# First transform of the input in four 64x64 tiles of TensorE, by even and odd rows

### Which function is being tuned?

```python
def _attn_ref(x, v, pos_emb, w1, w2):
    B, S, D = x.shape                                # 1, 12480, 128
    h_mlp = np.maximum(pos_emb @ w1, 0.0) @ w2       # pos_emb: 12480 x 64
    window = np.exp(-0.01 * np.arange(S, dtype=np.float32))[:, None]
    h_filt = h_mlp * window
    u = x * v
    L = 2 * S
    Uf = np.fft.rfft(u, n=L, axis=1)
    Hf = np.fft.rfft(h_filt, n=L, axis=0)
    y = np.fft.irfft(Uf * Hf[None, :, :], n=L, axis=1)[:, :S, :]
    return (x * y).astype(np.float32)

def _moe_ref(x, w_in, w_out):                        # d_ff = 2048
    r = np.maximum(x @ w_in, 0.0)
    return (r * r) @ w_out
# _moe2_ref: the same with max(h,0) + alpha*min(h,0) in place of the square
```

### What does the change do?

The 98 rows of the input are reordered to 49 even ones on partitions 0 to 48 and 49 odd ones on partitions 64 to 112; the gap is filled with zeros, so operands have 113 partitions. Each "u" matmul becomes eight: for each of two blocks, the real and the imaginary part and the even and odd rows, in the four 64x64 tiles of the array, each of 49 rows, 64 stationary columns and 49 moving columns. The even half lands in one bank, the odd half in another; ScalarE copies the odd half out to SBUF and DVE forms even + odd and even - odd. The "r" matmuls keep their form, on 113 partitions. Chunks run as four "r" and eight "u", four times over; loads of x and v come in pairs of chunks, and in two halves of rows.

```diff
+ROWS = 64 + HALF_R
+ROW_AT = np.concatenate([np.arange(HALF_R), 64 + np.arange(HALF_R)])
...
-    order = "u" + "ruuru" * 8 + "u" * 7
-    chunks = [(kind, order[:n].count(kind)) for n, kind in enumerate(order)]
+    order = ("r" * 4 + "u" * 8) * 4
+    chunks = [(kind, (order[:n].count(kind) + (FIRST_R if kind == "r" else 0)) % (R_CHUNKS if kind == "r" else U_CHUNKS))
+              for n, kind in enumerate(order)]
...
-        def load_chunk(j):
-            at = slice(CH * j, CH * (j + 1))
-            if j >= X_SLOTS:
-                sp.wait_ge(spec_done, place["u", j - X_SLOTS] + 1)
-            sp.dma_start(x_slots[:, j % X_SLOTS], ap["x_seq"][:, at, :]).then_inc(x_loaded[j % X_SLOTS], 16)
-            wait(sp, u_ready, j - V_SLOTS + 1)
-            sp.dma_start(v_slots[:, j % V_SLOTS], ap["v_seq"][:, at, :]).then_inc(v_loaded[j % V_SLOTS], 16)
+        def load_pair(i):
+            at, x, v = slice(2 * CH * i, 2 * CH * (i + 1)), i % (X_SLOTS // 2), i % (V_SLOTS // 2)
+            if 2 * i >= X_SLOTS:
+                sp.wait_ge(spec_done, place["u", 2 * i - X_SLOTS + 1] + 1)
+            for odd in range(2):
+                rows, own = slice(HALF_R * odd, HALF_R * (odd + 1)), slice(64 * odd, 64 * odd + HALF_R)
+                sp.dma_start(x_pairs[own, x], ap["x_seq"][rows, at, :]).then_inc(x_loaded[x], 16)
+            wait(sp, u_ready, 2 * i - V_SLOTS + 2)
+            for odd in range(2):
+                rows, own = slice(HALF_R * odd, HALF_R * (odd + 1)), slice(64 * odd, 64 * odd + HALF_R)
+                sp.dma_start(v_pairs[own, v], ap["v_seq"][rows, at, :]).then_inc(v_loaded[v], 16)
...
+        sp.wait_ge(slots_cleared, 2)
+        for i in range(U_CHUNKS // 2):
+            load_pair(i)
...
-                at = slice((8 * i + n) * R, (8 * i + n + 1) * R)
-                last = nc.tensor.matmul(two_banks(i % 4)[:R, n * P:(n + 1) * P], pos_sb[:, at], w1_sb,
+                at = slice((8 * i + n) * ROWS, (8 * i + n + 1) * ROWS)
+                last = nc.tensor.matmul(two_banks(i % 4)[:ROWS, n * P:(n + 1) * P], pos_sb[:, at], w1_sb,
...
-            for c in range(CH):
-                data = x_slots[:, j % X_SLOTS, c, :] if kind == "u" else h_sb[:, CH * j + c, :]
-                last = nc.tensor.matmul(two_banks(n % 3)[:, 256 * c:256 * c + 2 * R], data,
-                                        dft98_sb[:], start=True, stop=True)
+                for c in range(CH):
+                    for blk in range(NB):
+                        last = by_quarters(n, x_slots[:, j % X_SLOTS, c], c, blk)
+            else:
+                for c in range(CH):
+                    last = nc.tensor.matmul(two_banks(n % 3)[:, 256 * c:256 * c + 2 * R], h_sb[:, CH * j + c, :],
+                                            dft98_sb[:], start=True, stop=True)
             last.then_inc(spec_done, 1)
+
+        def by_quarters(n, data, c, blk):
+            first = HALF_R * (NB * c + blk)
+            for part in range(2):
+                for odd in range(2):
+                    rows = slice(64 * odd, 64 * odd + HALF_R)
+                    last = nc.tensor.matmul(ps[HALF[part], 2 * (n % 3) + odd, first:first + HALF_R],
+                                            data[rows, N1 * blk:N1 * (blk + 1)], dft98_sb[rows, R * part:R * part + HALF_R],
+                                            start=True, stop=True, tile_position=(64 * odd, N1 * part))
+            return last
...
+            kind, j = chunks[n]
             act.wait_ge(spec_done, n + 1)
-            for part in range(2):
-                src, dst = stage1_part(n, 0, part)
-                last = nc.scalar.copy(dst, src)
+            if kind == "r":
+                for part in range(2):
+                    src, dst = stage1_part(n, j, 0, part)
+                    last = nc.scalar.copy(dst, src)
+            else:
+                if j >= 2:
+                    act.wait_ge(copied_1, place["u", j - 2] + 1)
+                odd_half = ps[:, 2 * (n % 3) + 1, :8 * HALF_R]
+                last = nc.scalar.copy(odd_sb[:, j % 2], odd_half)
             last.then_inc(copied_0, 1)
...
+        def add_odd_rows(n, j):
+            even, odd = (m.rearrange("p (c b k) -> p k b c", c=CH, b=NB) for m in (
+                ps[:, 2 * (n % 3), :8 * HALF_R], odd_sb[:, j % 2]))
+            for band, op in enumerate((ALU.add, ALU.subtract)):
+                out = a_u_out[:, HALF_R * band:HALF_R * (band + 1), :, CH * j:CH * (j + 1)]
+                last = nc.vector.tensor_tensor(out, even, odd, op)
+            last.then_inc(copied_1, 1)
+
+        nc.vector.memset(x_slots[32:64], 0.0).then_inc(slots_cleared, 1)
+        nc.vector.memset(v_slots[32:64], 0.0).then_inc(slots_cleared, 1)
         for i in range(MLP_FILLS):
             window_fill(i)
         for n, (kind, j) in enumerate(chunks):
-            dve.wait_ge(spec_done, n + 1)
+            dve.wait_ge(copied_0, n + 1)
             if kind == "r":
-                dve.wait_ge(copied_0, n + 1)
                 add_shifted_block(n, j)
             else:
-                for part in range(2):
-                    src, dst = stage1_part(n, 1, part)
-                    last = nc.vector.tensor_copy(dst, src)
-                last.then_inc(copied_1, 1)
+                add_odd_rows(n, j)
...
+def spread_rows(m):
+    spread = np.zeros((ROWS, *m.shape[1:]), m.dtype)
+    spread[ROW_AT] = m[ROW_ORDER]
+    return spread
```

More of the change, by code:

```diff
@@ L536, in long_convolution @@
     w1_and_window, w2_sb = carve(2 * P), carve(2 * P)
-    w1_sb, window_sb = w1_and_window[:, :P], w1_and_window[:R, P:]
-    dft98_sb = carve(2 * R)[:R]
+    w1_sb, window_sb = w1_and_window[:, :P], w1_and_window[:ROWS, P:]
+    dft98_sb = carve(2 * R)[:ROWS]
     shared = taken[0]
     CH, X_SLOTS, V_SLOTS = 4, 8, 4
-    h_sb = carve(HID, P)[:R]
+    h_words = carve(HID, P)
+    h_sb = h_words[:ROWS]
     gt_words = gt[:].rearrange("p h b n w -> p (h b n w)")
-    x_slots = gt_words.rearrange("p (b c n) -> p b c n", b=X_SLOTS, c=CH)[:R]
-    v_slots = carve(V_SLOTS, CH, P)[:R]
+    x_slots = gt_words.rearrange("p (b c n) -> p b c n", b=X_SLOTS, c=CH)
+    v_slots = carve(V_SLOTS, CH, P)
+    x_pairs, v_pairs = (m.rearrange("p (a b) c n -> p a (b c) n", b=2) for m in (x_slots, v_slots))
     stage_1_end = taken[0]
-    pos_sb = a_u[:, :HID * R]
+    pos_sb = a_u[:, :HID * ROWS]
+    FIRST_R = 9
+    odd_sb = h_words.rearrange("p h n -> p (h n)")[:, FIRST_R * CH * P:FIRST_R * CH * P + 2 * 8 * HALF_R].rearrange(
+        "p (s w) -> p s w", s=2)
     taken[0] = shared
@@ L553, in long_convolution @@
     filt = carve(2, 2, 4 * P)
-    assert taken[0] <= shared + HID * P
+    assert taken[0] <= shared + FIRST_R * CH * P
     SUMS = 3
@@ L602, in long_convolution @@
     R_CHUNKS, U_CHUNKS = HID // CH, P // CH
-    order = "u" + "ruuru" * 8 + "u" * 7
-    chunks = [(kind, order[:n].count(kind)) for n, kind in enumerate(order)]
+    order = ("r" * 4 + "u" * 8) * 4
+    chunks = [(kind, (order[:n].count(kind) + (FIRST_R if kind == "r" else 0)) % (R_CHUNKS if kind == "r" else U_CHUNKS))
+              for n, kind in enumerate(order)]
     place = {chunk: n for n, chunk in enumerate(chunks)}
-    units_end = place["r", R_CHUNKS - 1] + 1
+    units_end = max(place["r", j] for j in range(R_CHUNKS)) + 1
     EARLY_UNITS, EARLY_FILTER = units_end + 2, units_end + 3
@@ L613, in long_convolution @@
     mlp_done, h_windowed = sem("mlp_done"), sem("h_windowed")
-    x_loaded = [sem(f"x_loaded{b}") for b in range(X_SLOTS)]
-    v_loaded = [sem(f"v_loaded{b}") for b in range(V_SLOTS)]
+    x_loaded = [sem(f"x_loaded{b}") for b in range(X_SLOTS // 2)]
+    v_loaded = [sem(f"v_loaded{b}") for b in range(V_SLOTS // 2)]
+    slots_cleared, odd_copied = sem("slots_cleared"), sem("odd_copied")
     u_ready, spec_done = sem("u_ready"), sem("spec_done")
@@ L718, in gate_free @@
             return -(-(RAWS * 512 + (n + 1) * S // GATES) // 512)
-        step = HID // POS * R
+        step = HID // POS * ROWS
         for i in range(POS):
@@ L723, in sync_program @@
             sp.dma_start(pos_sb[:, at], ap["pos_t"][:, at]).then_inc(pos_loaded[i], 16)
-        for j in range(U_CHUNKS):
-            load_chunk(j)
+        sp.wait_ge(slots_cleared, 2)
+        for i in range(U_CHUNKS // 2):
+            load_pair(i)
         sp.wait_ge(spec_done, units_end)
@@ L772, in gpsimd_program @@
         for j in range(U_CHUNKS):
[L773 to L776, removed]
+            x = x_slots[:ROWS, j % X_SLOTS]
+            if j % 2 == 0:
+                pool.wait_ge(x_loaded[j % X_SLOTS // 2], 32 * (j // X_SLOTS + 1))
+                pool.wait_ge(v_loaded[j % V_SLOTS // 2], 32 * (j // V_SLOTS + 1))
+            nc.gpsimd.tensor_tensor(x, x, v_slots[:ROWS, j % V_SLOTS], ALU.mult).then_inc(u_ready, 1)
         def add_products(k):
@@ L1014, in gate_half, with stage1_part @@
         nc.vector.tensor_tensor(x, y, x, ALU.mult).then_inc(gated, 1)
-    def stage1_part(n, blk, part):
```

(19 more changed lines are left out.)

### Where does the old version spend its time?

How to read it: one execution, slowest core, us unless ns; L and a number is a source line. 1 busy time by engine, 2 the same in 40 slices (tenths; PEclk the granted TensorE clock), 3 DMA queues, 4 the chain that set the end, 5 groups by cost and what they waited for, 6 DMA issues and landing times.

```text
span 1359.6 us, 20841 instructions
## 1 busy us (share of the span) xinstructions
PE 1351.2 (99%) x7391; PEld 1135.4 (84%) x7391; DVE 1125.2 (83%) x1409; ACT 1128.3 (83%) x1513; POOL 180.1 (13%) x200
## 2 busy tenths in 40 slices
PE   9999999999999999999999999999999999999999
PEld 8988888888888888888888888888888888888887
DVE  6889899568798879888888878887888878887888
ACT  3678888368888888888888888888888888888887
POOL 4547888310000000000000000000000000000000
PEclk9999999999999999999999999999999999999999
DMA  8548996620000000000000000000000000000000
GB/s 270 175 127 255 283 292 219 197 73 29 24 10 31 33 24 9 8 9 1 8 8 9 8 0 8 8 8 1 8 8 8 8 0 9 8 8 0 8 9 15
DMA packets 53551, 75.42 MB, mean 55 GB/s; under 512 B 5317, under 2 KB 37547, under 8 KB 53467
## 3 DMA queue, kind: packets, MB, share of 16 engines
q1 hardware_dynamic: 52299, 73.45, 17.0%
q10 hardware_dynamic: 1104, 0.73, 0.2%
q0 software_dynamic: 64, 0.07, 0.0%
HBM read 54.93 MB, written 19.23 MB: 55 GB/s over the span
## 4 chain that ended last, share of the span: by engine, by line
PE 95%; DVE 2%; ACT 1%; DMA 1%; issue 1%; POOL 0%; SPq 0%; ACTq 0%; DVEq 0%
PE ps L215 13%; PE ps L230 13%; PE ps L216 13%; PE ps L217 13%; PE ps L231 13%; PE ps L232 13%; PE ps L843 5%; PE ps L882 4%; PE ps L858 3%; PE ps L935 3%; PE ps L866 2%; PE ps L851 1%; PE ps L826 1%; DVE stage L431 0%; DVE g_lo L445 0%
## 5 line engine op out<-in xcount | busy, mean ns | idle before, releaser
L445 DVE TENSOR_TENSOR g_lo<-stage,g_hi 128x1024 fp32r<-128x1024 f32 (+2 forms) x196 | 234.8, 1198 | 150.1 <-ACT g_hi L340 149.5
L230 PE MATMUL ps<-g_hi,w_hi 128*128 128x512 f32 (+2 forms) x800 | 308.9, 386 | 1.1 <-DVE x_lo L421 0.7
L215 PE MATMUL ps<-x_hi,w_hi 128*128 128x512 f32 (+2 forms) x800 | 309.9, 387 | 0.0
L216 PE MATMUL ps<-x_hi,w_lo 128*128 128x512 f32 (+2 forms) x800 | 307.3, 384 | 0.0
L217 PE MATMUL ps<-x_lo,w_hi 128*128 128x512 f32 (+2 forms) x800 | 307.2, 384 | 0.0
L231 PE MATMUL ps<-g_hi,w_lo 128*128 128x512 f32 (+2 forms) x800 | 307.1, 384 | 0.0
L232 PE MATMUL ps<-g_lo,w_hi 128*128 128x512 f32 (+2 forms) x800 | 307.1, 384 | 0.0
L350 ACT ACTIVATE relu<-ps 128x1024 f32<-128x1024 f32 (+2 forms) x200 | 201.6, 1008 | 95.4 <-PE ps L217 93.0
L431 DVE SCALAR_TENSOR_TENSOR stage<-stage,alpha_sb 128x512 f32<-128x512 f32 (+2 forms) x400 | 276.5, 733 | 0.3
L383 ACT ACTIVATE stage<-ps,sign_sb 128x512 f32<-128x512 f32 (+2 forms) x400 | 250.8, 673 | 1.3 <-PE ps L217 0.3
L480 DVE TENSOR_TENSOR g_lo<-g,g_hi 128x1024 fp32r<-128x1024 f32 (+2 forms) x200 | 239.3, 1197 | 12.4 <-ACT g_hi L371 12.2
(11 more groups left out here) (71 smaller groups left out, 1277.6 us busy)
## 6 DMA issues: line engine op xcount, KB each, us to landing
g_dram<-work SPq DMA_DIRECT2D x48, 256.0 KB, 3.8
work<-dft_back SPq DMA_DIRECT2D x66, 128.0 KB, 3.8
gt<-g_dram SPq DMA_DIRECT2D x10, 784.0 KB
gt<-x_seq SPq DMA_DIRECT2D x32, 196.0 KB
work<-v_seq SPq DMA_DIRECT2D x32, 196.0 KB
work<-dft_forward SPq DMA_DIRECT2D x49, 128.0 KB, 3.7
x<-x_gate SPq DMA_DIRECT2D x16, 390.0 KB, 4.8
out_t<-x SPq DMA_DIRECT2D x23, 256.0 KB, 2.0
```

Source lines behind the costliest of these rows:

```text
L215: nc.tensor.matmul(into[:, c, :t], w_hi[k][:, at], x_hi[layer][:, :t], start=True, stop=False)
L216: nc.tensor.matmul(into[:, c, :t], w_lo[k][:, at], x_hi[layer][:, :t], start=False, stop=False)
L230: nc.tensor.matmul(acc[layer][:, :t], w_hi[k][:, at], hi[:, c], start=first, stop=False)
L445: nc.vector.tensor_tensor(lo[:, :, :t], g2[at][:, :, :t], hi[:, :, :t].bitcast(FP32), ALU.subtract).then_inc(g2_lo_ready, 1)
```

### How long did it take before?

| what | before |
|---|---|
| time, median of 3 runs | 1364.1 us (1361.94 to 1364.37) |
| the profiled execution: its time, its span | 1361.73 us, 1359.6 us |
| PE busy over the span | 1351.2 us (99%) |
| DVE, ACT, POOL busy over the span | 1125.2, 1128.3, 180.1 us |
| granted TensorE clock | 1.00 in all windows read |
| 15 to 85 us: first to last chunk of the first transform | PE busy 9.7 to 10.0 us of each 10 |

### What did the forecast say?

The prediction took TensorE to bound the kernel where the change acts. It added 16 us for u chunks, about 1.4 at the start and 0.5 at the end: 1364 + 18 = 1382 us, range 1366 to 1394 us.

### What happened to the run time?

The edit cost 2.6% of the run time.

The changed kernel takes 1397.9 us (median of 4, 1397.4 to 1402.3) against 1364.2 us: 33.7 us more between the medians; the ratio is 1.0258, 95% interval 1.0234 to 1.0281, so it is 2.6% slower. The profiled execution is the slowest of the four, 1402.33 us with a span of 1400.3 us, so its stretches can add up to a few us more than those of the median.

A forecast was written before the change was run, and what follows sets the result against it.

The forecast's parts named there:

- TensorE sets the pace before the change: First transform: TensorE runs chunks back to back, 336 instructions in 57.3 us, 1.37 us for a chunk of eight.
- A small instruction costs 0.029 us, since two more row tiles do not lift the change of weights: TensorE, u chunks: 64 small instructions at 0.029 us, priced from the inverse transform's fold, make 1.87 us in place of 1.37.
- the 16 us more: TensorE, u chunks: 1.87 us in place of 1.37, times 32, adds 16 us.
- TensorE's time is the sum of its instructions: Changed stage: u chunks at 1.87 us, r chunks at 1.37 to 1.44 us, plus 1.4 and 0.5 us at the ends.
- DVE's two operations cost 0.57 to 0.60 us each, as the copies did: DVE, u chunks: two operations of 392 columns, estimated from copies at 0.57 to 0.60 us each, leave its work about the same.
- the claim that DVE does not set the pace: Changed stage: DVE's work stays about the same and ScalarE's on a u chunk halves, so neither sets the pace.
- the way to the other side that the prediction named: Weights load behind computing row tiles; TensorE under 1.2 us a u chunk, DVE paces at 60.5 us, 1361 us; faster: chance 0.14.
- Loads have more time than before: Changed stage: loads and GpSimd have more time than before; no time was added for them.
- 1.4 us at the start, for a u chunk that used to run while the last window fill was awaited: Stage start: about 1.4 us added, since a u chunk used to run during the wait for the last window fill.
- 0.5 us at the end, later stages unchanged: Stage end: 0.5 us added because DVE waits for ScalarE's copy; later stages are unchanged.

### Why was the prediction wrong?

The direction was right by luck, the size was not: 18 us were forecast, with a range up to 1394 us, and 33.7 us were measured. The main cause of the measured outcome is that TensorE no longer gets its many small instructions in time, and that its granted clock is lower behind the waits. In the profiled execution the changed stage lasted 99.0 us in place of 65.5. TensorE's work in it would be an estimated 56.5 us at the full clock, less than before; to that came 18.1 us in which it stood still with nothing to release it, stopping in the middle of chunks where the program has no wait, and an estimated 21.8 us because the clock was below full.

The runs bear this out in part. With the same products in half as many instructions the kernel took 1388.5 us (9.4 us back), and the 18.1 us fell to 6.5; part of the gain is that this form also keeps TensorE busy for less (39.2 us for its tile matmuls in place of 47.0). In that kernel part of the output lands in the wrong place. With x, v and the tables in whole transfers as well it took 1376.0 us (another 12.5 back), so data were short right behind the instructions. The last 11.8 us against the kernel before are not isolated. DVE's work on the chunks had grown from 59.5 us to 71.7, in a stage that had taken 65.5 and now took 75.5; and DVE idled for 8.1 us more, waiting for r chunks, two bursts of which took 7.6 us in place of 5.6, at a lowered clock. No run changed DVE's work alone, and none held the clock up.

Point by point:

- *TensorE sets the pace before the change.* Right: it was busy for all but 0.3 us of the 65.5 us stage.
- *A small instruction costs 0.029 us, since two more row tiles do not lift the change of weights.* Wrong, and not in the direction of the miss. 64 of them took 1.08 us, 0.017 us each, so a u chunk cost TensorE less than before (1.08 against 1.37 us), not 0.5 us more. The price came from matmuls of the same columns in two column tiles and over 98 rows (2.00 us for 64); four tiles by rows and columns run faster. By this term alone the kernel should have gained: the 16 us more that it put into the forecast had the right sign for the kernel by accident, and that is the luck. The Trainium skill, "TensorEngine Tiling (Array Packing)", section "Instruction Overhead", puts an overhead of about 60 cycles on a matmul. At 2.4 GHz and for each of the 64 instructions that would be an estimated 25 ns, or 1.6 us a chunk; the trace disagrees, with 17 ns.
- *TensorE's time is the sum of its instructions.* This is the step that failed and made the time long: the prediction added up what TensorE does and put its waits for its own program, and the clock, at nothing. 18.1 us of waits and an estimated 21.8 us at a lowered clock stood in their place. The burst of 1024 matmul and weight instructions ran in pieces of 254, 3.7 to 5.9 us from one start to the next, where the pieces themselves took 2.1 to 2.3 us at the full clock. With the instructions halved and the arithmetic kept the idle time was 6.5 us; with half of the tile matmuls left out, arithmetic and all, 6.8 us, and the kernel took 1384.4 us.
- *The clock.* The prediction said nothing of it. TensorE never paused in this stage before, and its granted clock was 1.00. Now it fell behind the waits: from 85 to 95 us it stood at 0.50, the 1.2 GHz level, and there a piece of 127 tile matmuls took 3.66 us in place of 2.1 to 2.3. Over the stage the tile matmuls took 47.0 us where an estimated 34.6 would do at the full clock; how much of these 12.4 us would otherwise have been spent waiting for instructions is open. Four r chunks took 7.7 to 7.9 us in place of 5.5: some 9 us over four bursts, paid by matmuls whose form the change hardly touched. With the tables padded, so that TensorE waited for 1.5 us and not 4.5 ahead of the first burst, that burst ran at 1.00 and took 5.6 us. With u and r chunks interleaved the kernel took 1390.1 us, and of its executions one took 1383.4 us at a mean clock of 0.994 and one 1396.9 at 0.981.
- *DVE's two operations cost 0.57 to 0.60 us each, as the copies did.* One came every 0.76 to 0.78 us (each lasts 0.83, and in a row they overlap a little). The profile before had it: the adds from PSUM took 353 ns for 192 columns and 369 for 200, 2 ns for each further column, which gives 753 ns for 392; the copy of 392 columns took 569. With 1.52 us for a u chunk and 1.44 for an r chunk DVE alone needs 72 us for a stage that took 65.5, so the claim that DVE does not set the pace was not safe either. So the way to the other side that the prediction named (TensorE under 1.2 us, DVE at 60.5 us, 1361 us) had its first half come true, and would have been slower all the same.
- *Loads have more time than before.* They have, and need more. A transfer of 49 rows ran at a DMA share of 0.45 and some 170 to 180 GB/s; one of 98 rows at 0.92 and 271 at the start of the stage before (18 to 20.45 us). The Trainium skill, "DMA: Bandwidth & Descriptors", section "Why a DMA increments its semaphore by 16 and not by 1", says that the engines used are the largest number up to 16 that divides the outer size: 7 of 16 for 49 rows, a share of 0.44, and the trace agrees. With transfers of 128 rows alone the kernel gained 2.3 us, 1.4 of which can be the chip's, since instructions were short first.
- *1.4 us at the start, for a u chunk that used to run while the last window fill was awaited.* The first chunk started 4.4 us later: the 113-row table of the transform landed 23.0 us after its issue, at 24.77 us, and the first chunk waited for it. 113 is a prime, and by the same rule its transfer has one engine. Padded to 128 rows it was there in time (it and the small tables beside it landed within 5.5 us of their issue) and the first chunk started at 20.20 us, no later than the 20.45 us of the kernel before; the kernel gained 2.3 us by it, again with 1.4 that can be the chip's.
- *0.5 us at the end, later stages unchanged.* Small, but 2.9 us and not 0.5: that is what the part behind the stage took more in the profiled execution, 1.3 of it before the transform of u begins.

### What carries over to other kernels?

Cutting matmuls into smaller ones is paid in instructions: compare how long the engine needs for one block of its program (here 256 instructions in 2.2 us) with how fast blocks come (here every 3.7 to 5.9 us), and prefer the form with the fewest instructions for the same tiles. A stop in the middle of a group that has no wait inside it is the sign to look for. Count the clock as well: a stage in which TensorE starts to wait can lose as much to the clock as to the waits (here an estimated 21.8 us beside 18.1). An uneven row count is a cost of the layout: look at how many DMA engines 49 or 113 rows get, and pad. And price an operation that reads PSUM by the slope of the same kind of operation in the profile, not by a copy of the same size.

### What did the runs show of the hardware that was not expected?

- Four 64x64 tiles at work together took 17 ns for each 49-column instruction at the full clock (64 in 1.08 us), and 28 ns for each 98-column one (32 in 0.91 us).
- Once at half, the granted clock can stay there under full load: in the interleaved kernel TensorE was busy without a gap from 47.81 to 72.6 us, and the window from 55 to 65 us shows 10.00 us busy at 0.50. In the kernel before, the same engine, as busy, held 1.00. Whether the small tiles keep it down was not tried apart from the waits, and is open.
- Two shortages in series hide each other: whole transfers brought 2.3 us and padded tables 2.3 us, each alone, and 12.5 us together once TensorE had its instructions; which of the two brought the 12.5 was not tried. What makes one block take 3.7 us and another 5.9 is open too; with transfers in 16 engines the spacing was no shorter (62.38 to 66.34 us, 3.96, and 34.40 to 39.20 us, 4.80).
